# Starting addresses of TensorE's moving operands: some tiles of stage two begin at other byte offsets

## The diff under test

The tiles `y2_h[1]` and `y2_l[1]` get rows of 520 elements for 512 in use, so that their three tiles of 512 columns begin 32 bytes further on in each row. `g2_h` and `g2_l` are each cut into two tensors, and unused tensors between them set their starts. Counted from the common offset before, the starts modulo 256 are 0, 32 and 64 in `y2_h[1]`, 96, 128 and 160 in `y2_l[1]`, about 16 in the first tensors of `g2_h` and `g2_l`, and about 128 in the second. `y2_h[0]` and `y2_l[0]`, the weights, the results, the waits and the order of the work stay as they are.

```diff
+SHIFT_Y = 8
+SHIFT_G = (4, 32)
...
-    g2_h = sb("g2_h", [P, 2, G], F32R)
+    over_x_l = sb("over_x_l", [P, 2 * G])
     assert 2 * KT * WIDE == 6 * G
     y2_h[0] = sb("y2_h0", [P, KT, G], F32R)
     y2_l[0] = sb("y2_l0", [P, KT, G], F32R)
-    g2_l = sb("g2_l", [P, 2, G], F32R)
-    y2_h[1] = sb("y2_h1", [P, KT, G], F32R)
-    y2_l[1] = sb("y2_l1", [P, KT, G], F32R)
+    y2_h[1] = sb("y2_h1", [P, KT * (G + SHIFT_Y)], F32R)[:, :].rearrange("p (t n) -> p t n", t=KT)
+    y2_l[1] = sb("y2_l1", [P, KT * (G + SHIFT_Y)], F32R)[:, :].rearrange("p (t n) -> p t n", t=KT)
+    between = sb("between", [P, 2 * (512 - KT * SHIFT_Y) + SHIFT_G[0]])
+    g2_h, g2_l = [None, None], [None, None]
+    for par in range(2):
+        g2_h[par] = sb(f"g2_h{par}", [P, G], F32R)
+        g2_l[par] = sb(f"g2_l{par}", [P, G], F32R)
+        if par == 0:
+            between_g = sb("between_g", [P, SHIFT_G[1] - SHIFT_G[0]])
+    after_g = sb("after_g", [P, 512 - SHIFT_G[1]])
...
-                          lambda t: y2_h[gg][:, t, :], lambda t: y2_l[gg][:, t, :],
+                          lambda t: y2_h[gg][:, t, 0:G], lambda t: y2_l[gg][:, t, 0:G],
...
-                mm(bank[t][:, :], wq_l[:, f, cols], g2_h[:, f % 2, :], start=f == 0, stop=False)
-                mm(bank[t][:, :], wq_h[:, f, cols], g2_h[:, f % 2, :], start=False, stop=False)
+                mm(bank[t][:, :], wq_l[:, f, cols], g2_h[f % 2][:, :], start=f == 0, stop=False)
+                mm(bank[t][:, :], wq_h[:, f, cols], g2_h[f % 2][:, :], start=False, stop=False)
...
-                ins = mm(bank[t][:, :], wq_h[:, f, t * P:(t + 1) * P], g2_l[:, f % 2, :], start=False, stop=f == NF2 - 1)
+                ins = mm(bank[t][:, :], wq_h[:, f, t * P:(t + 1) * P], g2_l[f % 2][:, :], start=False, stop=f == NF2 - 1)
```

More of the change, by code:

```diff
@@ L626, in low2 @@
             pool.wait_ge(s_g2h, n + 1)
-            nc.gpsimd.tensor_tensor(g2_l[:, par, :], g2[:, par, :], g2_h[:, par, :].bitcast(F32),
+            nc.gpsimd.tensor_tensor(g2_l[par][:, :], g2[:, par, :], g2_h[par][:, :].bitcast(F32),
                                     ALU.subtract).then_inc(s_g2l, 1)
@@ L796, in y2_high @@
         def y2_high(g, gg, t):
-            nc.scalar.copy(y2_h[gg][:, t, :], y2[:, t, bass.ds(g * G, G)]).then_inc(s_yh, 1)
+            nc.scalar.copy(y2_h[gg][:, t, 0:G], y2[:, t, bass.ds(g * G, G)]).then_inc(s_yh, 1)
         def piece2(i):
@@ L814, in high2 @@
                 act.wait_ge(s_used, n - 1)
-            nc.scalar.copy(g2_h[:, n % 2, :], g2[:, n % 2, :]).then_inc(s_g2h, 1)
+            nc.scalar.copy(g2_h[n % 2][:, :], g2[:, n % 2, :]).then_inc(s_g2h, 1)
         def fold(n):
@@ L1069, in y2_low @@
             dve.wait_ge(s_yh, KT * g + t + 1)
-            nc.vector.tensor_tensor(y2_l[gg][:, t, :], y2[:, t, bass.ds(g * G, G)],
-                                    y2_h[gg][:, t, :].bitcast(F32), ALU.subtract).then_inc(s_yl, 1)
+            nc.vector.tensor_tensor(y2_l[gg][:, t, 0:G], y2[:, t, bass.ds(g * G, G)],
+                                    y2_h[gg][:, t, 0:G].bitcast(F32), ALU.subtract).then_inc(s_yl, 1)
         def piece2(i):
```

## The computation

```python
def _moe_ref(x, w1, w2, w3, w_out):
    a = x @ w1                       # 384 -> 1024
    b = x @ w2
    h = a * b @ w3
    return h @ w_out                 # 1024 -> 384

def _moe2_ref(x, w_in, w_out):       # stage two
    h = x @ w_in                     # 384 -> 2048
    g = h * np.cos(h)
    return g @ w_out                 # 2048 -> 384
```

## Baseline

| what | value |
|---|---|
| median of three runs | 791.84 us |
| span of the profiled execution | 791.5 us |
| PE (TensorE matmul) busy | 784.8 us (99%) |
| PEld (weight load) busy | 677.2 us (86%) |
| DVE (VectorE) busy | 426.4 us (54%) |
| ACT (ScalarE) busy | 376.4 us (48%) |
| POOL (GpSimd) busy | 346.9 us (44%) |
| share of PE in the chain that ended last | 96% |

### One profiled run, no edit

One profiled execution on the slowest core, in us unless ns is written; L12 is line 12 of the kernel. 1 busy time (PEld: TensorE's weight loads), 2 busy tenths in 40 slices (PEclk: granted clock), 3 DMA queues, 4 the chain that ended last, 5 costly groups with the idle time before them and its releaser, 6 DMA issues.

```text
span 791.5 us, 15800 instructions
## 1 busy us (share of the span) xinstructions
PE 784.8 (99%) x6500; PEld 677.2 (86%) x6500; DVE 426.4 (54%) x639; ACT 376.4 (48%) x647; POOL 346.9 (44%) x279
## 2 busy tenths in 40 slices
PE   8999999999999999999999999999999999999998
PEld 5999999888999888998888888888888888888886
DVE  7988555543644433123289555546555554554553
ACT  4634222222222222224367667656665765665664
POOL 2646766556566553111224335334333432433432
PEclk9999999999999999999999999999999999999999
DMA  8864444342344320202221010000001001000001
GB/s 316 286 226 153 128 145 147 96 133 89 102 141 144 88 88 22 80 0 68 73 79 41 2 41 0 1 6 35 1 1 40 1 1 40 1 1 38 4 1 40
DMA packets 47594, 57.32 MB, mean 72 GB/s; under 512 B 21793, under 2 KB 34210, under 8 KB 47522
## 3 DMA queue, kind: packets, MB, share of 16 engines
q1 hardware_dynamic: 34898, 45.83, 17.9%
q10 hardware_dynamic: 12624, 10.49, 4.3%
HBM read 46.86 MB, written 9.44 MB: 71 GB/s over the span
## 4 chain that ended last, share of the span: by engine, by line
PE 96%; DVE 1%; DMA 1%; issue 1%; ACT 0%; DVEq 0%; SPq 0%
PE p_h L1165 25%; PE p_acc L1165 13%; PE p_b L1165 12%; PE p_a L1165 12%; PE p_out L1386 8%; PE p_out L1382 8%; PE p_out L1383 8%; PE p_s L1189 2%; PE p_y L1201 2%; PE p_y L1205 1%; PE p_kv L1193 1%; PE p_acc L1314 1%; PE p_acc L1303 1%; DMA y_transposed<-yT 1%; PE p_b L1321 0%
## 5 line engine op out<-in xcount | busy, mean ns | idle before, releaser
L627 POOL TENSOR_TENSOR g_l<-g,g_h 128x512 fp32r<-128x512 f32 x96 | 149.8, 1560 | 241.7 <-ACT g_h L815 241.7
L1114 DVE TENSOR_TENSOR g<-angle,p_h 128x512 f32<-128x512 f32 x96 | 65.8, 685 | 109.2 <-ACT angle L824 109.2
L490 POOL TENSOR_TENSOR g_l<-g,g_h 128x384 fp32r<-128x384 f32 (+1 forms) x56 | 71.8, 1283 | 119.5 <-ACT g_h L664 119.5
L1382 PE MATMUL p_out<-g_h,wq_l 128*128 128x512 f32 x288 | 112.0, 389 | 0.0
L1165 PE MATMUL p_h<-y_l,wi_h 128*128 128x512 f32 x288 | 112.0, 389 | 0.0
L1383 PE MATMUL p_out<-g_h,wq_h 128*128 128x512 f32 x288 | 112.0, 389 | 0.0
L1165 PE MATMUL p_h<-y_h,wi_l 128*128 128x512 f32 x288 | 112.0, 389 | 0.0
L1165 PE MATMUL p_h<-y_h,wi_h 128*128 128x512 f32 x288 | 112.0, 389 | 0.0
L815 ACT CAST g_h<-g 128x512 fp32r<-128x512 f32 x96 | 59.7, 622 | 67.5 <-PE p_out L1386 42.4
L659 ACT COPY g<-p_a 128x384 f32<-128x384 f32 (+1 forms) x56 | 29.4, 525 | 116.2 <-PE p_a L1165 114.5
L820 ACT ACTIVATE angle<-angle 128x512 f32<-128x512 f32 x96 | 60.6, 632 | 49.6 <-DVE angle L1124 49.4
(11 more groups left out here) (118 smaller groups left out, 1638.7 us busy)
## 6 DMA issues: line engine op xcount, KB each, us to landing
krT_raw<-in_kr_dims SPq DMA_DIRECT2D x24, 512.0 KB, 4.1
kr_raw<-in_kr_tokens SPq DMA_DIRECT2D x24, 384.0 KB, 4.8
v_raw<-in_v_tokens SPq DMA_DIRECT2D x24, 192.0 KB, 4.8
x_raw<-y_transposed SPq DMA_DIRECT2D x24, 192.0 KB, 2.5
out<-out_sb SPq DMA_DIRECT2D x17, 256.0 KB, 2.0
stage_b<-in_moe_w_in SPq DMA_DIRECT2D x8, 384.0 KB, 3.2
stage_b<-in_moe_w_out SPq DMA_DIRECT2D x8, 384.0 KB, 3.1
y_transposed<-yT ACTq DMA_DIRECT2D x24, 96.0 KB, 2.6
```

The lines of the kernel that those rows point to most:

```text
L490: nc.gpsimd.tensor_tensor(g1_l[:, n % 2, cols], g1[:, n % 2, cols], g1_h[:, n % 2, cols].bitcast(F32), ALU.subtract).then_inc(s_gl, 1)
L627: nc.gpsimd.tensor_tensor(g2_l[:, par, :], g2[:, par, :], g2_h[:, par, :].bitcast(F32), ALU.subtract).then_inc(s_g2l, 1)
L1114: nc.vector.tensor_tensor(g2[:, n % 2, :], angle[:, n % 2, :], p_h[n % 4][:, :], ALU.mult).then_inc(s_g2, 1)
L1382: mm(bank[t][:, :], wq_l[:, f, cols], g2_h[:, f % 2, :], start=f == 0, stop=False)
```

## Timing with the edit

Change in run time: +1.3%.

The kernel takes 801.38 us after the change (median of four runs, 801.06 to 804.26) against 791.81 us before: a ratio of 1.0127, 95% interval 1.0115 to 1.0139. It is slower by 9.6 us.

A forecast was written before the change was run, and what follows sets the result against it. The prediction took TensorE alone to set stage two's time, at 226.7 ns between matmul starts. It expected that distance to stay and the changes to sum to 0, giving 791.8 us, range 787.0 to 794.0 us.

The forecast's parts named there:

- TensorE alone sets the time of stage two, by the distance between starts: Stage two: 18 matmuls per hidden and project pair recur after 4.08 us, 226.7 ns between starts, with TensorE waiting for nothing.
- no row of the kernel before shows a matmul of this size with another offset: Stage two, 512 columns: nothing ties the 14 ns to the address, so distance stays 226.7 ns and changes sum to 0.
- about 14 ns per matmul do not depend on the columns: Stage two: 212.6 of 226.7 ns go to columns; only the rest could depend on operand start, at most 16.8 us back.
- the strongest way to end slower: Stage two: operands off the common offset pay 14 ns again in 1,200 matmuls, about 808.6 us; slower by over 0.2%: 0.21.
- the writers of the moved tiles have room: GpSimd, busy 149.8 us, waits 241.7 us for input; slower writes show only after the last pair, some tenths of a us.

## Review

### Why the prediction was wrong

The main cause is that the moving operands no longer begin at the same offset modulo 256 as the weights that are loaded beside them. In the kernel before, both begin at multiples of 256 bytes in stage two, and a matmul of 512 columns follows the last one after 226.7 ns. With moving operands 32 to 160 bytes off, project (the nine matmuls by `wq`) went to 233.7 ns, and hidden (the nine by `wi`) to 232.8 ns in the groups whose `y2` tiles were moved and to 228.8 ns in those whose tiles were not; over 1,701 matmuls that is 9.4 of the 9.6 us lost. With all starts put back and the tiles left in their new places the kernel took 791.80 us, so the places are not the cause. Two more runs show that it is the relation and not the start by itself. With only the weights shifted by 32 bytes and every moving operand at its old offset, the kernel took 806.38 us. With weights and moving operands shifted together it took 791.93 us, as before the change.

- *That TensorE alone sets the time of stage two, by the distance between starts* was right: TensorE's matmuls show no idle time after the change either, and the distances alone add up to the loss.
- *That no row of the kernel before shows a matmul of this size with another offset, so that the distance stays at 226.7 ns and the changes add up to 0* is the step that failed: it took a missing row for a price of nothing. The runs showed 6 to 7 ns on the matmuls whose operand moved, and 2 ns on average on the unmoved ones behind them. No row with 512 columns had another offset, but the prologue, the first 50 us or so, held one with 384: there `wo` is the moving operand and begins 128 bytes off a multiple of 256, while its weights `w3t` begin at one. Timeline of TensorE of the kernel before, 8 matmuls in each row:

```profile
36.02 1.56 PE L1300 MATMUL p_acc<-wo_h,w3t_h 128*128 128x384 f32 x8
37.43 1.57 PE L1303 MATMUL p_acc<-wo_l,w3t_h 128*128 128x384 f32 x8
```

  The distance is (37.43 - 36.02) / 8 = 176 ns, where matmuls of the same width in stage one, with equal offsets, have 173.5 ns. That row could have been read before, and it hints at a price above zero. That the offset makes these 2 to 3 ns is not shown, since no run gave `wo` the offset of `w3t`; with 128 bytes between the two, the distances (restarts left out) average 175.8 to 176.0 ns in seven kernels, and with 96 bytes 176.6 ns in one. The prediction compared widths where it should have looked for another offset.
- *That about 14 ns per matmul do not depend on the columns, are alike in two stages and are a fixed cost of changing weights, the only part that a start could act on* was not shown. The 14 ns come from a line through two widths, so that they are alike at both follows from the working and supports nothing. The price of the offset came on top of the 226.7 ns, and it is no fixed sum per matmul either: 32 bytes cost nothing at 384 columns (173.5 ns with only the weights shifted). What the 14 ns are made of was not tried.
- *That the strongest way to end slower is 14 ns a second time on the 1,200 matmuls whose operand moved, 808.6 us* had the right direction, and two of its factors were off. The price is some 6 to 7 ns and not 14. And the number of matmuls is larger than that of the moved operands, since a matmul in disagreement leaves later ones disturbed: with only `g2` shifted by 32 bytes, hidden, of which nothing had moved, came back from 234 to 226 ns only at its ninth matmul, and gave 3.6 of the 9.2 us read from the trace. So costs of single tiles need not add up: `g2` alone by 32 bytes cost 9.2 us and `y2` alone 4.5 us, the change with both 9.4 us. In the change half of `g2` lies 160 bytes off, so the parts are not quite the same, and how they combine was not taken apart.
- *That the writers of the moved tiles have room* was right: GpSimd, which writes `g2_l`, had 241.7 us of idle time before that work and 255.0 us after the change.

The Trainium skill, "TensorE: Matmul & The Clock Gate", section "Step-by-step: what each phase is for", says: "Loading the next tile's weights doesn't steal SBUF read bandwidth from the running matmul." Here the same loads of 188 ns leave the matmuls at 226.7 ns or put them at 233 ns, depending on where the two operands begin relative to each other; the measurement decides. That the two reads hinder each other is the nearest reading, and no run shows it. The Trainium skill, "SBUF — State Buffer", section "Specifications (TRN2)", gives lines of 16 bytes and a penalty for each cross to a new one. All starts here are multiples of 32 bytes, so the number of lines is the same in all kernels, and that rule alone would make no difference; the runs show one of 6 to 7 ns a matmul.

What stays open is the mechanism inside the chip. The runs show that the relative start counts and that a disturbance lasts beyond the matmul that causes it, in some cases for one matmul and in others for eight or more. This looks like two streams of reads that fall out of step and come back; no row shows the reads themselves.

### What to carry to other kernels

Where float32r matmuls of 512 columns each have weights loaded beside them, let weights and moving operands begin at the same offset modulo 256 bytes; a padded row or a small tensor ahead of a buffer cost 3% of such a matmul here (7.0 of 226.7 ns) without any wait for another engine in the profile. Read it in the distance between starts, since TensorE's busy share stayed at 99%, and look at the matmuls that run in between too, because the ones that pay need not be the ones whose operand moved. Before calling an address harmless, look in the trace for matmuls that already run with another one.

### What the runs showed of the hardware that was not expected

- The price depends on the width. With weights shifted by 32 bytes, matmuls of 512 columns in stage one went to about 233 ns, but those of 384 columns by `w1` and `w2` stayed at 173.5 ns, as before. In the prologue, with a difference of 128 bytes, the same width takes 2 to 3 ns more; that the offset does this is not shown.
- A disturbance outlives its cause. After project with `g2` 160 bytes off, hidden of the groups whose `y2` was not moved is back at 227 ns after one matmul; with 128 bytes it takes five, and with 32 bytes eight. With only `y2` moved, project behind it is not back after its nine.
- Already in the kernel before, stage one seems to pay this carry, although its weights and moving operands agree: the matmuls of 512 columns right behind a burst of small attention matmuls, into `p_acc` from 169.7 us on, follow each other, after a first distance of 339 ns, after 230, 236, 229, 232 and 231 ns and then 227 ns. Those into `p_b`, which come 18 matmuls later, are at 226.6 ns (high by high, mean over stage one). No run was made of that alone. The prediction read one stretch of stage two and could have seen here that this width does not always run at 226.7 ns.
